# Attention ahead of two mixtures of experts: who splits K, who copies the widest turned tile, and where the row sums are taken

### What is the reference?

```python
# B, H, S, D = 4, 8, 576, 64; then N = 2304 tokens of 512, 8 experts, F = 1024
scores = (q @ k.T) / sqrt(D);  scores[causal] = -1e9
a = exp(scores - scores.max(-1));  a /= a.sum(-1) + 1e-9
local = a @ v
q_p = phi(q)                                   # relu / exp map, plus 1
mem_out = (q_p @ M_prev) / (q_p @ z_prev + 1e-6)
x = g * mem_out + (1 - g) * local              # g = sigmoid(beta), by head
x = moe_top1(x)                                # one of 8 experts for each token
out = moe_dense(x)                             # all 8 experts, weighted by a normalized P
```

### What does the change do?

GpSimd, not VectorE, subtracts K's high part, behind relu and the combining of a head. ScalarE, not VectorE, copies the turned tile 3 of each head, ahead of the exponential of the step. V gets a 65th column of ones for each block and head, so that the product with V carries the row sums; the exponential no longer accumulates them, the widths of the output matmuls go from (96, 96, 96, 128, 64) to (65, 65, 65, 130, 65), and V is loaded in runs of 64 floats instead of 640.

```diff
-    VW = 96
+    VW = MW                                   # MW = D + 1
-    FREE, FOUND = NI * D + 32, 480
+    FREE, FOUND = 352, 480
...
-        redl = sb("redl", [P, 4, NI, D])
+        redl = sb("redl", [P, 4, NI, MW])
-        rsum = sb("rsum", [P, 4, NI])
...
+        def copied(eng, t):
+            if t < 0:
+                return
+            if t % NI == NI - 2:
+                eng.wait_ge(s_pta, t // NI + 1)
+            else:
+                eng.wait_ge(s_ptc, t + 1 - (t + 2) // NI)
...
-                sp.dma_start(rawv[:, j, 0:NI * 2 * D], v[m]).then_inc(s_v_in[j], 16)
+                sp.dma_start(rawv[:, j].rearrange("p (a w) -> p a w", w=MW)[:, :, 0:D],
+                             v[m].rearrange("p (a d) -> p a d", d=D)).then_inc(s_v_in[j], 16)
...
 # GpSimd
+            def k_low(m, t):
+                pool.wait_ge(s_hi, 4 * (m - 1) + 2 * t + 1)
+                g.tensor_tensor(kl[:, m % 2, t], rawk[:, m % 2, t], kh[:, m % 2, t].bitcast(F32), ALU.subtract).then_inc(s_kl, 1)
...
-                        if t == 0 and exists(b, last, mm + 1, PH):
-                            relu(b * PH + mm + 1)
+                        if exists(b, last, mm + 1, PH):
+                            if t == 0:
+                                relu(b * PH + mm + 1)
+                            k_low(b * PH + mm + 1, t)
...
 # TensorE, turn and output: the waits on s_ptc become copied(pe, ...)
-                width = (VW, VW, VW, 2 * D, D)[i]
+                width = 2 * MW if i == NI - 2 else MW
                 for j in range(i + 1):
-                    at = (2 * j + h % 2) * D
-                    mm_ = t_.matmul(pso[0:rows, i * D:i * D + width], pt[:, par, j * rows:(j + 1) * rows],
+                    at = (2 * j + h % 2) * MW
+                    mm_ = t_.matmul(pso[0:rows, i * MW:i * MW + width], pt[:, par, j * rows:(j + 1) * rows],
...
 # ScalarE
-                if i == 0:
-                    after(act, s_wt, n - 3)
-                a_.activation(prob[:, i, 0:w], sc[:, i, 0:w], ACT.Exp, bias=nmax[:, i:i + 1], scale=-1.0,
-                              accum_out=rsum[:, h % 4, i:i + 1]).then_inc(s_p, 1)
+                a_.activation(prob[:, i, 0:w], sc[:, i, 0:w], ACT.Exp, bias=nmax[:, i:i + 1],
+                              scale=-1.0).then_inc(s_p, 1)
+
+            def widest_turned(t):
+                par = t % 2
+                act.wait_ge(s_pt, t + 1)
+                after(act, s_o, t - 1)
+                a_.activation(pt[:, par, 0:(NI - 1) * P], pst[:, par, 0:(NI - 1) * P], ACT.Copy).then_inc(s_pta, 1)
...
+                    if steps[s - 2][1] == NI - 2 and exists(b, last, s - 2, T):
+                        widest_turned(b * T + s - 2)
                     softmax(b, h, i)
...
 # VectorE
             def turned(t, h, i):
+                if i == NI - 2:
+                    return
...
-                dve.wait_ge(s_p, 5 * n + 5)
-                v_.tensor_scalar(den[:, par, :, 1], rsum[:, h % 4], 1e-9, None, ALU.add).then_inc(s_den, 1)
+                v_.tensor_scalar(den[:, par, :, 1], redl[:, h % 4, :, D], 1e-9, None, ALU.add).then_inc(s_den, 1)
...
-                    if s % 10 in (4, 6) and exists(b, last, h // 2 + 1, PH):
-                        k_low(b * PH + h // 2 + 1, (4, 6).index(s % 10))
```

More of the change, by code:

```diff
@@ L184, in attention @@
         flat = c["weights_raw"][:].rearrange("p c w -> p (c w)")
-        nq, nk, nv = 2 * WS, 2 * S, NI * 2 * D + 32
+        nq, nk, nv = 2 * WS, 2 * S, NI * 2 * MW
         rawq = flat[:, 0:2 * nq].rearrange("p (j t w) -> p j t w", j=2, t=2)
@@ L300, in attention @@
         s_ptc = sem("pt_ready")
+        s_pta = sem("widest_pt_ready")
         s_o = sem("out_psum")
@@ L480, in relu @@
                 g.tensor_scalar(phi[:, m % 2], rawp[:, m % 2], 0.0, None, ALU.max).then_inc(s_relu, 1)
+            def k_low(m, t):
+                pool.wait_ge(s_hi, 4 * (m - 1) + 2 * t + 1)
+                g.tensor_tensor(kl[:, m % 2, t], rawk[:, m % 2, t], kh[:, m % 2, t].bitcast(F32), ALU.subtract).then_inc(s_kl, 1)
             def combine(n, b, h):
                 par = h % 2
-                local = redl[:, h % 4]
+                local = redl[:, h % 4, :, 0:D]
                 memory = redm[:, h // 2 % 2, :, h % 2, 0:D]
@@ L586, in turn @@
                 pe.wait_ge(s_p, t + 1)
-                after(pe, s_ptc, t - 1)
+                copied(pe, t - 2)
                 pe.sem_inc(s_passed, 1)
@@ L597, in output @@
                 par, rows = (h * NI + i) % 2, (TAIL if i == NI - 1 else P)
-                pe.wait_ge(s_ptc, t + 1)
+                copied(pe, t)
                 if i == 0:
                     after(pe, s_red, n)
-                width = (VW, VW, VW, 2 * D, D)[i]
+                width = 2 * MW if i == NI - 2 else MW
                 for j in range(i + 1):
-                    at = (2 * j + h % 2) * D
-                    mm_ = t_.matmul(pso[0:rows, i * D:i * D + width], pt[:, par, j * rows:(j + 1) * rows],
+                    at = (2 * j + h % 2) * MW
+                    mm_ = t_.matmul(pso[0:rows, i * MW:i * MW + width], pt[:, par, j * rows:(j + 1) * rows],
                                     rawv[:, slot(n // 2), at:at + width], start=(j == 0), stop=(j == i),
@@ L614, in x_turn @@
                 pe.wait_ge(s_x, b * H)
-                pe.wait_ge(s_ptc, b * len(steps) + s - 2)
+                copied(pe, b * len(steps) + s - 3)
                 for cc in range(DC):
@@ L746, in copy_out @@
                 after(act, s_x, n - 3)
-                a_.activation(redl[:, h % 4], pso[:, 0:NI * D].rearrange("p (i d) -> p i d", d=D),
+                after(act, s_wt, n - 3)
+                a_.activation(redl[:, h % 4], pso[:, 0:NI * MW].rearrange("p (i d) -> p i d", d=MW),
                               ACT.Copy).then_inc(s_red, 1)
@@ L799, in scalar_program @@
             batches(body)
+            widest_turned(NH * NI - 2)
             last_copied(2)
@@ L814, in vector_program @@
             v_.memset(warm[:], 0.0).then_inc(s_warm, 1)
-            v_.memset(rawv[:, :, NI * 2 * D:], 0.0)
+            v_.memset(rawv.rearrange("p j (a w) -> p (j a) w", w=MW)[:, :, D:MW], 1.0)
             v_.memset(mz[0:D, :, 1, :], 0.0)
@@ L831, in q_low @@
                 v_.tensor_tensor(at, rawq[D:P, m % 2, t], at.bitcast(F32), ALU.subtract).then_inc(s_ql, 1)
-            def k_low(m, t):
-                dve.wait_ge(s_hi, 4 * (m - 1) + 2 * t + 1)
-                v_.tensor_tensor(kl[:, m % 2, t], rawk[:, m % 2, t], kh[:, m % 2, t].bitcast(F32), ALU.subtract).then_inc(s_kl, 1)
             def first_relu():
@@ L1869, in a_count @@
                 return also
-            pe.wait_ge(r["s_ptc"], 5 * NH)
+            pe.wait_ge(r["s_ptc"], 4 * NH)
             r_hidden(0, None, beside_hidden, between_first)
```

### What does the profiler show before the change?

One profiled execution on the slowest core, in us unless ns is written; L12 is line 12 of the kernel. 1 busy time (PEld: TensorE's weight loads), 2 busy tenths in 40 slices (PEclk: granted clock), 3 DMA queues, 4 the chain that ended last, 5 costly groups with the idle time before them and its releaser, 6 DMA issues.

```text
span 2091.3 us, 33809 instructions
## 1 busy us (share of the span) xinstructions
PE 2045.7 (98%) x11708; PEld 1856.3 (89%) x11708; DVE 1466.1 (70%) x2795; ACT 877.1 (42%) x1874; POOL 714.9 (34%) x613
## 2 busy tenths in 40 slices
PE   7999989999999999999999999999999999999997
PEld 6888879999999989988988998998998998899896
DVE  7887789776768777656676666666667665665663
ACT  6666655554543333333343433433334333333341
POOL 3343341111242423433442432442444342343242
PEclk9999999999999999999999999999999999999999
DMA  7534238677341221221231221221222222122120
GB/s 250 183 112 135 98 109 278 218 225 241 122 142 51 81 62 60 81 71 53 80 107 55 72 81 61 61 81 61 61 81 91 61 81 70 52 81 76 57 69 31
DMA packets 115337, 211.31 MB, mean 101 GB/s; under 512 B 20976, under 2 KB 20976, under 8 KB 115184
## 3 DMA queue, kind: packets, MB, share of 16 engines
q1 hardware_dynamic: 108496, 187.68, 28.7%
q0 software_dynamic: 6400, 20.98, 2.9%
q10 hardware_dynamic: 288, 0.66, 0.1%
HBM read 188.29 MB, written 20.97 MB: 100 GB/s over the span
## 4 chain that ended last, share of the span: by engine, by line
PE 88%; DVE 6%; issue 3%; ACT 0%; POOL 0%; DMA 0%; DVEq 0%; SPq 0%; ACTq 0%; POOLq 0%
PE b_pso L1787 12%; PE b_pso L1789 12%; PE b_pso L1788 12%; PE b_psp L1733 11%; PE b_psp L1736 11%; PE b_psp L1735 11%; PE a_pso L605 2%; PE b_psp L1142 2%; PE b_psp L1144 2%; PE b_psp L1143 2%; PE b_pso L1142 2%; PE b_pso L1144 2%; PE b_pso L1143 2%; DVE a_sc L866 1%; DVE a_pt L875 1%
## 5 line engine op out<-in xcount | busy, mean ns | idle before, releaser
L1554 POOL TENSOR_TENSOR b_w2l<-b_w2r,b_w2h 128x512 fp32r<-128x512 f32 x184 | 232.1, 1295 | 878.2 <-ACT b_w2h L1972 878.2
L1733 PE MATMUL b_psp<-b_x,b_ah 128*128 128x384 f32 x1344 | 450.5, 335 | 0.0
L1787 PE MATMUL b_pso<-b_w2h,b_hh 128*128 128x512 f32 x1152 | 449.6, 390 | 0.4 <-DVE b_acc L2415 0.4
L1736 PE MATMUL b_psp<-b_x,b_al 128*128 128x384 f32 x1344 | 449.8, 335 | 0.0
L1735 PE MATMUL b_psp<-b_x,b_ah 128*128 128x384 f32 x1344 | 449.4, 334 | 0.0
L1789 PE MATMUL b_pso<-b_w2h,b_hl 128*128 128x512 f32 x1152 | 449.4, 390 | 0.0
L1788 PE MATMUL b_pso<-b_w2l,b_hh 128*128 128x512 f32 x1152 | 449.2, 390 | 0.0
L2415 DVE SCALAR_TENSOR_TENSOR b_acc<-b_pso,b_prob,b_acc 128x512 f32<-128x512 f32 x252 | 189.0, 750 | 262.5 <-PE b_pso L1789 255.2
L2008 ACT ACTIVATE b_p1u<-b_psp 128x384 f32<-128x384 f32 x96 | 46.5, 484 | 574.9 <-PE b_psp L1736 574.9
L1789 PEld LDWEIGHTS b_pso<-b_w2h,b_hl 128*128 128x128 f32 x1152 | 216.2, 188 | 45.2
L1733 PEld LDWEIGHTS b_psp<-b_x,b_ah 128*128 128x128 f32 x1344 | 252.3, 188 | 4.2
(11 more groups left out here) (358 smaller groups left out, 3611.0 us busy)
## 6 DMA issues: line engine op xcount, KB each, us to landing
dense_raw<-in_moe_w SPq DMA_DIRECT2D x192, 256.0 KB, 3.7
b_w2r<-in_moe_w SPq DMA_DIRECT2D x192, 256.0 KB, 2.9
weights_raw<-in_moe_w SPq DMA_DIRECT2D x176, 256.0 KB, 4.0
weights_raw<-in_q SPq DMA_DIRECT2D x30, 320.0 KB, 4.4
weights_raw<-in_k SPq DMA_DIRECT2D x32, 288.0 KB, 4.0
y_sorted<-dense_raw SPq DMA_DIRECT2D x11, 512.0 KB, 4.6
y_sorted<-r_y POOLq DMA_DIRECT2D x22, 256.0 KB, 3.9
weights_raw<-in_p SPq DMA_DIRECT2D x16, 320.0 KB, 4.0
```

The source lines that it names most:

```text
L1554: g_.tensor_tensor(w2l[:, j, :], w2r[:, j, :], w2h[:, j, :].bitcast(F32), ALU.subtract).then_inc(s_wl, 1)
L1733: t_.matmul(bank, ah[:, i, d, col], bh[i][:, d, :], start=(first and d == 0), stop=False, skip_group_check=True)
L1736: m = t_.matmul(bank, al[:, i, d, col], bh[i][:, d, :], start=False, stop=(d == CH - 1), skip_group_check=True)
L1787: t_.matmul(o, hh[:, f, tok], w2h[:, f, :], start=(q == 0), stop=False)
```

### How fast was the old version?

| what | value |
|---|---|
| median of 3 runs | 2092.32 us |
| the profiled execution: its own time, and its span | 2093.01 us, 2091.3 us |
| busy, PE / PEld / DVE / ACT / POOL | 2045.7 / 1856.3 / 1466.1 / 877.1 / 714.9 us |
| L739 ACT ACTIVATE, one for each step | x160, 602 ns mean |
| L1554 POOL TENSOR_TENSOR 128x512 (second mixture, a low part by GpSimd) | x184, 1295 ns mean |
| window 0:60 us: PE, DVE busy | 47.72, 48.51 us |
| waits, 0:300 us: PE L605 for DVE L875 | 16.2 us in 32 waits |
| chain, whole span: PE | 88% |

### Did it help?

The edit hardly moved the run time (+0.18%).

The changed kernel takes 2096.26 us, the median of 20 runs (2095.14 to 2098.63), against 2093.02 us for 20 runs of the kernel before: a ratio of 1.0018, 95% interval 1.0012 to 1.0025. It is slower by about 4 us; forecast was 2076 us, faster by 16.

The account below looks back on a forecast made before the run. TensorE was taken to set attention's pace; 12 us of its idle time, 1 to 2 us in the first 60 us and about 2 us from narrower output matmuls summed to 16 us: 2076 us, 2064 to 2086 in 8 of 10 cases.

Parts of the forecast that it names:

- TensorE then sets the pace: Attention, some 272 us: with VectorE and ScalarE lighter, TensorE, busiest at 75.4 of 80 us, was to be the limit.
- wins 12 us of its idle time: Attention: TensorE idles 4.6 of 80 us, 15.7 us over 272 us; three quarters of it, 12 us, was counted on.
- the 16 us of the sum: Whole kernel: 12 us of TensorE's idle time, 1 to 2 us in the first 60 us, about 2 us from output matmuls.
- VectorE gives up 12.9 of 66.4 us: Attention, 80 us stretch: VectorE loses K's low parts, 6.7 us, and the widest copies, 6.2 us.
- ScalarE's copies free VectorE of 6.2 us: Attention, 80 us stretch: the widest copies, 6.2 us on VectorE, become 9 ScalarE copies of about 591 ns, 5.3 us.
- ScalarE, which was to get lighter: Attention, 80 us stretch: ScalarE gives up 8.8 us of row-sum reads and takes 5.3 us of copies.
- hand over 188 ns earlier: Attention: without its row-sum read, each exponential on ScalarE was to hand over 188 ns earlier.
- GpSimd has a pair of heads in hand: Attention: GpSimd's 9 subtractions of about 1.5 us, 13 us onto 29 us, finish with a pair of heads to spare.
- Narrower output matmuls: Attention's output matmuls: 31 columns fewer in the 108 records of 275 ns, estimated at about 2 us.
- The way to a slower end that was named: Attention: GpSimd and VectorE slow each other, ScalarE's copy delays exponentials some 0.5 us in 32 heads: 2100 us; slower, chance 0.05.

### Why was the prediction wrong?

**The main cause.** The changed kernel took 2096.26 us against 2093.02 us, where 2076 us was predicted, because GpSimd's subtraction of K's high part, which reads two tensors, does not run at the same time as two operations of VectorE: Q's low part, and the denominators, five columns taken from SBUF. The later one stands still until the other is all but done. With the subtraction replaced by a longer GpSimd operation at the same place that reads one tensor, and all else of the change kept, the kernel took 2078.25 us. So the subtraction in its two-tensor form costs 18 us: the 14 us that were to be gained, and 4 us more. Eight heads of attention at full clock say the same: 70.2 us before, 71.4 with the change, 66.9 in that run, which is 18 us over 32 heads. That run leaves out K's low part, which changes numbers, not the number or size of any other engine's operations. Whether it is the second tensor that makes the difference, or the kind of operation (a subtraction of tensors, a multiplication by a constant), was not separated.

**TensorE then sets the pace, and wins 12 us of its idle time.** Right as a limit, wrong for this kernel. With GpSimd's operation reading one tensor, TensorE was busy 142.27 of the 145 us from 100 to 245 us, and the gain was 13.9 us, near the 16 us of the sum. With the change as it is, TensorE's busy time there fell from 136.54 to 134.46 us.

**VectorE gives up 12.9 of 66.4 us.** This is the step that failed: what left was counted, what comes back was put at nothing. From 100 to 245 us of both traces, K's low parts (12.7 us) and the widest copies (11.0 us) went out, 23.7 us. Back came Q's low parts, 15.6 to 22.8 us, and the second denominators, 2.8 to 10.2 us: 14.6 us. VectorE's busy time fell by 7.6 us; other operations that fell differently into the window make up the rest. The Trainium skill, in "SBUF — State Buffer", section "Who interferes with whom", says that a VectorE instruction with two SBUF inputs contends with a GpSimd instruction that reads SBUF. The trace agrees for Q's low part, which has two: started 0.08 us behind GpSimd's subtraction it took 2.02 us instead of 0.82. The same section says that a VectorE instruction in a mode that uses both of its ports contends with GpSimd too, and that there whoever issues first gets the shared pair of ports for its whole instruction. A five-column denominator, which has one SBUF input, started 0.04 us behind the subtraction, took 1.41 us instead of 0.16 and ended 0.03 us after it; that fits this rule, but no run here shows in which mode it ran.

**Not the sum but the place.** VectorE had less to do with the change and the kernel was still slower. The loop takes two heads in ten steps, five to a head. In steps 3 to 5 of such a pair VectorE does two maxima, two copies, the denominators and the next head's maximum with hardly a pause, and TensorE's next tile waits for them. There 0.75 us of K's low part went out and 1.25 us of standstill came in. From a head's first maximum to the next head's, in pairs without router work, the first half of a pair went from 7.78 to 8.46 us, the second from 8.21 to 7.95. With only the first of the two subtractions of a pair made to read one tensor, the halves were 7.70 and 7.06 us, as with both, and the kernel took 2083.64 us.

**ScalarE's copies free VectorE of 6.2 us.** They bring nothing while VectorE stands behind GpSimd or does K itself. With K's low parts back on VectorE and the copy and the ones kept, the kernel took 2091.96 us against 2092.14; with the copy alone put back on VectorE it took 2093.96 us, some 2 us less than with the whole change. The copy and the ones together are worth 5.7 us when GpSimd's operation reads one tensor (2078.25 us with them, 2083.94 without). With the change, Q's low part took 1427 ns in the mean; with the copy back on VectorE, 1130 ns: VectorE arrives sooner and stands longer. ScalarE, which was to get lighter, did not: 877.1 us busy before, 879.1 us after. Nor did an exponential hand over 188 ns earlier, since the 188 ns of a row-sum read were not all added to it: the exponential that began at 185.02 us in the kernel before ended at 185.53, and its read ran from 185.43 to 185.62, 0.09 us longer.

**GpSimd has a pair of heads in hand.** Right: no wait of TensorE for K's low part stands in the trace of the changed kernel, and an even longer GpSimd operation did no harm. The subtraction took 1422 ns, against some 1.5 us estimated.

**Narrower output matmuls, "about 2 us".** The 108 records went from 15.5 to 14.9 us, so 0.6 us of 80, which would be 2 us over 272 us, as estimated; the whole time does not show it.

**The way to a slower end that was named** was this one, GpSimd and VectorE slowing each other, together with ScalarE's copy holding back the exponential, at 2100 us. It had a chance of 0.05, which was too little. The first part was the cause. The second is there in part: in the first half of a pair without router work the exponential of a head's first tile starts 0.16 us after its maximum, against 0.05 us with the copy back on VectorE, and in the two heads of a batch with the most router work 1.4 to 1.7 us after it, against 1.0 to 1.2. It is not what made the kernel slower: the first half of a pair takes 8.46 us with the copy on either engine, and those two heads 11.6 and 9.8 us. The kernel before already showed the sign of the first part: Q's low part took 0.82 us alone and 1.22 us where the chain ran through it (at 192.47 us), in the middle of GpSimd's combining of a head.

**What stays open.** Of the 3.1 us between the two profiled spans, 1.6 us are there when the first mixture starts (298.80 and 300.39 us); the rest arises in the mixtures, where from that point the kernels with ScalarE's copy took 1793.06 to 1794.14 us and those without it 1792.46 to 1792.65 us. Why is not shown. The stretches of half clock fall differently in each profile (10.2 us of attention with the change, 6.8 us before), so one profile's attention says less than the pace of a pair. Nor is a run's whole time always its pace times 32 heads, and why is not shown: with K's low parts alone moved to GpSimd eight heads took 71.05 us against 70.20, and the kernel 2092.85 us against 2092.14.

### What carries over to other kernels?

Before work is moved from VectorE to GpSimd, look at what VectorE does beside it. In this kernel Q's low part and the small denominators were held and the maxima and the copies from PSUM were not, so find out which of VectorE's operations are, and add GpSimd's remaining time to each that can start while GpSimd's runs, above all if it is short and lies on the chain. A mean duration well above the shortest of the same shape, as Q's low part already showed, is the sign to look for. An engine's busy time tells nothing of this, since a standstill is counted as busy.

### What did the runs show of the hardware?

- An operation of 5 columns on VectorE stood 1.25 us behind a two-input GpSimd operation of 1.42 us, nearly its whole length. Behind a one-input GpSimd operation of 1.66 us the same one took 0.64 us, so it was held for 0.48 us and not to the end. The Trainium skill, in the section "Who interferes with whom" of "SBUF — State Buffer", makes no such difference among GpSimd instructions that read SBUF; here the measurement decides.
- The one-input GpSimd operation let VectorE go at about the same time after its own start, however late VectorE came: Q's low part (0.82 us alone) took 1.22, 1.10 and 0.89 us when it started 0.12, 0.24 and 0.45 us behind, so it was free 0.52 us after GpSimd's start each time, and the denominator, 0.06 us behind, after 0.54 us.
- VectorE's maxima, which read the mask from SBUF beside the scores from PSUM, and its copies from PSUM kept their time beside GpSimd's two-input subtraction: ten maxima of 384 columns took 0.55 to 0.56 us with K's low parts alone moved, 0.55 us at the shortest elsewhere.
- Which one stands is settled by who starts first, so making one VectorE operation earlier can turn a wait round: Q's low part 1427 to 939 ns, GpSimd's subtraction 1420 to 1773 ns.
- TensorE's clock in the changed kernel, from 72 to 84 us (columns as in the tables above, the granted clock third from the end): it fell to half, 1.2 of 2.4 GHz, after 4 us in which TensorE was busy 1.60 us. The five steps from 76.47 us took 10.38 us, against 8.46 us for the same steps of a pair at full clock in this kernel.

```profile
72.00:76.00 4.00, 1.60 (x15) 1.47 (x14) 3.74 (x15) 1.65 (x4) 0.00 (x0) 1.00 0.72 230
76.00:80.00 4.00, 4.00 (x23) 3.65 (x23) 2.23 (x10) 2.02 (x5) 0.20 (x1) 0.55 0.48 168
80.00:84.00 4.00, 4.00 (x23) 3.31 (x23) 0.90 (x4) 1.14 (x3) 3.85 (x4) 0.60 0.00 0
```
